# Attention and two MLPs on one core: gate, value and w2_in by Strassen's seven block products, one phase per product, tiles between phases through DRAM

## The edit

A product C = A B with A (weights) and B (tokens) cut in 2 x 2 blocks is made from seven block products instead of eight (Strassen's scheme in Winograd's form). A group is two 128-feature blocks by two chunks of 384 tokens by the 512 features of the sum, halved: seven products of 6 matmuls with 384 columns, 42 matmuls where there were 48. GpSimd makes the four sums of weight blocks and the four of token blocks, in fp32, before they are split in high and low parts. P1 is copied out of PSUM by ScalarE, P2 is added onto it there; P4 and P3 are added in PSUM onto banks that VectorE has read; five VectorE sums a group give the four output blocks. w_out and w2_out stay plain products.

Each product now runs over all tokens before the next begins: gate and value (36 groups), w_out (36 steps), w2_in (24 groups), w2_out (48 steps). The hidden tiles are stored to DRAM (u_mid, g_mid) and loaded again by the phase behind. PSUM is used as two sets of four banks by alternate groups. In w2_in's phase the minimum of the exponential moves from VectorE to GpSimd. The loops over pairs of heads and over chunks are written out.

```diff
--- before.py
+++ after.py
...
+        u_mid = nc.dram_tensor("u_mid", (NF1, P, TOK), FP32, kind="Internal").ap()
+        g_mid = nc.dram_tensor("g_mid", (NF2, P, TOK), FP32, kind="Internal").ap()
...
+        BSHAPE = [P, 7, KH, CH]
+        with ExitStack() as s:
+            B_f = [sb(f"B_f{c}", BSHAPE, FP32, s) for c in range(NC)]
+        with ExitStack() as s:
+            w2_f = sb("w2_f", [P, NF2, DM], FP32, s)
+        with ExitStack() as s:
+            w2_lo = sb("w2_lo", [P, NF2, DM], FP32R, s)
+        B_lo = [sb(f"B_lo{c}", BSHAPE, FP32R) for c in range(NC)]
...
+        RAW = (((0, 1)), ((6, 2)))
+        def raw_block(chunk, kh):
+            return B_f[chunk // 2][:, RAW[chunk % 2][kh], :, :]
+        PRODUCTS = {"P1": (0, 0, 0, True), "P6": (4, 4, 1, True), "P7": (5, 5, 2, True), "P5": (3, 3, 3, True),
+                    "P2": (1, 1, 0, False), "P4": (2, 6, 2, False), "P3": (6, 2, 3, False)}
+        ORDER = ("P1", "P6", "P7", "P5", "P2", "P4", "P3")
+        ORDER_0 = ("P1", "P6", "P7", "P2", "P4", "P5", "P3")
+        SUMS = ("U2", "X1", "C22", "C21", "C12")
...
+        def group(g):
+            if g < G1:
+                return 2 * (g // (2 * NC)) + g % 2, (g // 2) % NC
...
+            def load_u(s):
+                ch, pair = divmod(s, NP1)
+                e = NC * pair + ch // 2
+                sp.wait_ge(mid_out[e % 2], 16 * (e // 2 + 1))
+                if s >= EARLY + NS:
+                    sp.wait_ge(out1_done, s - NS + 1)
+                landed = step_slot(u_in_early, u_in, s)
+                src = u_mid[2 * pair:2 * pair + 2, :, ch * CH:(ch + 1) * CH].rearrange("f p t -> p f t")
+                sp.dma_start(step_slot(early_f, u_f, s)[:, :, :], src).then_inc(landed, 16)
...
+            def load_w2(first, end, landed):
+                for f in range(first, end):
+                    sp.dma_start(w2_f[:, f, :], w2_out[f * P:(f + 1) * P, :]).then_inc(landed, 16)
+            def load_g(s):
+                ch, pair = divmod(s, NP2)
+                g3 = NC * pair + ch // 2
+                sp.wait_ge(mid_out[g3 % 2], 16 * (NE // 2 + g3 // 2 + 1))
+                if s >= NS:
+                    sp.wait_ge(out2_done, s - NS + 1)
+                src = g_mid[2 * pair:2 * pair + 2, :, ch * CH:(ch + 1) * CH].rearrange("f p t -> p f t")
+                sp.dma_start(g_f[s % NS][:, :, :], src).then_inc(g_in[s % NS], 16)
...
+            for g3 in range(G3):
+                p, c = divmod(g3, NC)
+                if c == 0 and p < NP2 - 2:
+                    load_a(NM1 + p + 2)
+                if g3 > 0:
+                    store_g(g3 - 1)
+                if g3 == G3 - 4:
+                    sp.wait_ge(prod_done, 7 * (last_group(NM1 + NP2 - 3) + 1))
+                    for s in range(NS):
+                        load_g(s)
+                if g3 >= G3 - 2:
+                    sp.wait_ge(prod_done, 7 * (G1 + g3))
+                    first, end = ((0, W2_0), (W2_0, NF2))[g3 - (G3 - 2)]
+                    load_w2(first, end, w2_in_done[g3 - (G3 - 2)])
+            store_g(G3 - 1)
...
+            def a_add(m, i):
+                A = A_f[m % NA]
+                if i == 0:
+                    gp.wait_ge(a_in[m % NA], 64 * (m // NA + 1))
+                if i >= 2:
+                    gp.wait_ge(a_sums, 4 * m + i)
+                to, x, y, op = ((3, 6, 2, ALU.add), (5, 0, 6, ALU.subtract), (4, 3, 0, ALU.subtract),
+                                (6, 1, 4, ALU.subtract))[i]
+                gp.tensor_tensor(A[:, to, :, :], A[:, x, :, :], A[:, y, :, :], op).then_inc(a_sums, 1)
...
+            def b_add(bi, i):
+                A = B_f[bi % NC]
+                if i == 0 and bi < NC:
+                    gp.wait_ge(x_done, HP * ((2 * CH * (bi + 1) - 1) // S + 1))
+                elif i == 0:
+                    gp.wait_ge(y1_out, 4 * (bi - NC + 1))
+                if i >= 2:
+                    gp.wait_ge(b_sums, 4 * bi + i)
+                to, x, y = ((3, 6, 0), (5, 2, 6), (4, 2, 3), (6, 1, 4))[i]
+                gp.tensor_tensor(A[:, to, :, :], A[:, x, :, :], A[:, y, :, :], ALU.subtract).then_inc(b_sums, 1)
...
+                elif n == 9:
+                    b_add(0, 2 * h)
+                    b_add(0, 2 * h + 1)
+                    gp.wait_ge(b_sums, 2 * h + 2)
+                elif n == 10 and h == 0:
+                    b0_to_hi(0)
+                    b0_to_hi(1)
+                elif 10 <= n <= 12:
+                    at = 2 * (n - 10) + h - 1
+                    b0_to_hi(at + 2)
+                    b0_to_lo(at)
+                    gp.wait_ge(b_lo_pool, at + 1)
+                elif n == 13:
+                    b0_to_lo(5 + h)
+                    gp.wait_ge(b_lo_pool, 6 + h)
+                elif n == 14:
+                    b_add(1, 2 * h)
+                    b_add(1, 2 * h + 1)
+                    gp.wait_ge(b_sums, 4 + 2 * h + 2)
...
+            def times(e, at, out_of, i):
+                gp.wait_ge(sums_done, sums_by(2 * e + i, out_of))
+                tile = mid[e % 2][:, at[0], at[1], :]
+                src = {"C22": sum_x, "C21": sum_c, "C12": sum_u}[out_of][i][:, :]
+                gp.tensor_tensor(tile, src, tile, ALU.mult).then_inc(mul_done, 1)
+            WHERE = {"C22": (1, 1), "C21": (1, 0), "C12": (0, 1)}
...
+            for bi in range(NC, 2 * NC):
+                if bi == 2 * NC - 1:
+                    for i in range(8):
+                        a_add(NM1 + i // 4, i % 4)
+                for i in range(4):
+                    b_add(bi, i)
...
+            for g3 in range(G3):
+                p, c = divmod(g3, NC)
+                for i, (f, h) in enumerate(((1, 1), (0, 0), (1, 0), (0, 1))):
+                    gp.wait_ge(e_done, 4 * g3 + i + 1)
+                    tile = mid[g3 % 2][:, f, h, :]
+                    gp.tensor_scalar(tile, tile, 1.0, -1.0, ALU.min, ALU.add).then_inc(em_done, 1)
...
-            def hidden1(slots, dst, c, par, f):
-                for kt in range(KD):
-                    x_lo = X_lo[:, kt, bass.ds(c * CH, CH)]
-                    for i, (part, x) in enumerate(((0, x_hi[par][:, kt, :]), (1, x_hi[par][:, kt, :]), (0, x_lo))):
-                        last = pe.matmul(dst[:, 0:CH], in_cols(slots, part, kt, f), x,
-                                         start=(kt == 0 and i == 0), stop=(kt == KD - 1 and i == 2))
-                return last
...
+            def product(g, what):
+                m, c = group(g)
+                a, b, at, opens = PRODUCTS[what]
+                if what == "P1":
+                    if m < 2:
+                        pe.wait_ge(a_lo_pool, 2 * m + 2)
+                    else:
+                        pe.wait_ge(a_lo_done, 2 * (m - 2) + 2)
+                    bi = c if g < G1 else NC + c
+                    if bi == 0:
+                        pe.wait_ge(b_lo_pool, 7)
+                    else:
+                        pe.wait_ge(b_lo_done, 7 * bi)
+                    if 2 <= g < G1:
+                        pe.wait_ge(c11_used, g - 1)
+                    elif g >= G1 + 2:
+                        pe.wait_ge(elu_done, 4 * (g - 2 - G1) + 2)
+                    if g >= 2:
+                        pe.wait_ge(sums_done, 5 * (g - 1))
+                    if G1 <= g < G1 + 2:
+                        pe.wait_ge(y1_out, 2 * (NCH - 1 + g - G1))
+                elif what == "P2":
+                    pe.wait_ge(p1_out, g + 1)
+                elif what == "P4":
+                    pe.wait_ge(sums_done, sums_by(g, "X1"))
+                elif what == "P3":
+                    pe.wait_ge(sums_done, sums_by(g, "C22"))
+                j = m % NA
+                order = [(k, x, y) for k in range(KH) for x, y in ((A_hi, B_hi), (A_lo, B_hi), (A_hi, B_lo))]
+                for i, (k, x, y) in enumerate(order):
+                    closes = i == len(order) - 1
+                    last = pe.matmul(bank(g, at), x[j][:, a, k, :], y[c][:, b, k, :],
+                                     start=(opens and i == 0), stop=closes, skip_group_check=not opens)
+                last.then_inc(prod_done, 1)
...
+            def out1_step(s):
+                ch, pair = divmod(s, NP1)
+                if pair == 0:
+                    if ch < 2:
+                        pe.wait_ge(c11_used, G1 - 1 + ch)
+                        pe.wait_ge(sums_done, 5 * (G1 - 1 + ch))
+                    else:
+                        pe.wait_ge(y1_out, 2 * (ch - 1))
+                pe.wait_ge(u_lo_done, s + 1)
+                hi, lo = step_slot(early_hi, u_hi, s), step_slot(early_r, u_lo, s)
+                for i in range(2):
+                    f = 2 * pair + i
+                    if ch == 0:
+                        pe.wait_ge(wo_lo_done, f + 1)
+                    for d in range(KD):
+                        at = (4 * (ch % 2) + d) * BANK
+                        cols = slice(d * P, (d + 1) * P)
```

(164 more changed lines are left out.)

903 lines of the change are left out of this document (465 added, 438 removed).

## The computation

```python
def _attn_ref(q, k, v):
    B, H, S, D = q.shape            # 4, 8, 576, 64
    scores = (1.0 / np.sqrt(D)) * np.matmul(q, k.transpose(0, 1, 3, 2))
    pos = np.arange(S)
    mask = pos[:, None] // 64 >= pos[None, :] // 64
    scores = np.where(mask, scores, -1000000000.0)
    scores = scores - np.max(scores, axis=-1, keepdims=True)
    attn = np.exp(scores)
    attn = attn / (np.sum(attn, axis=-1, keepdims=True) + 1e-09)
    return np.matmul(attn, v)

def _moe_ref(x, w_gate, w_val, w_out):      # 512 x 1536, 512 x 1536, 1536 x 512
    g = x @ w_gate
    silu = g * (1.0 / (1.0 + np.exp(-g)))
    val = x @ w_val
    return silu * val @ w_out

def _moe2_ref(x, w_in, w_out):              # 512 x 2048, 2048 x 512
    h = x @ w_in
    g = np.where(h > 0.0, h, np.exp(np.minimum(h, 0.0)) - 1.0)
    return g @ w_out

def reference(**kwargs):
...
    attn_out = _attn_ref(**attn_kwargs)
    x = attn_out.transpose(0, 2, 1, 3).reshape(B * S, H * D)    # 2304 x 512
    x = _moe_ref(x=x, **moe_kwargs)
    return _moe2_ref(x=x, **moe2_kwargs)
```

## Baseline

| | |
|---|---|
| time, median of 3 | 1110.58 us (1108.0 to 1112.06) |
| profiled execution: span | 1106.8 us |
| PE (TensorE matmul) busy | 1092.4 us, 99% |
| DVE (VectorE) busy | 509.7 us, 46% |
| ACT (ScalarE) busy | 439.8 us, 40% |
| POOL (GpSimd) busy | 230.2 us, 21% |
| share of PE in the chain that ended last | 95% |
| DMA | 51.47 MB, 18,528 instructions in all |

### Its profile

One profiled execution on the slowest core, in us unless ns is written; L12 is line 12 of the kernel. 1 busy time (PEld: TensorE's weight loads), 2 busy tenths in 40 slices (PEclk: granted clock), 3 DMA queues, 4 the chain that ended last, 5 costly groups with the idle time before them and its releaser, 6 DMA issues.

```text
span 1106.8 us, 18528 instructions
## 1 busy us (share of the span) xinstructions
PE 1092.4 (99%) x6434; PEld 1027.2 (93%) x6434; DVE 509.7 (46%) x1035; ACT 439.8 (40%) x1061; POOL 230.2 (21%) x255
## 2 busy tenths in 40 slices
PE   8999999999999999999999999999999999999998
PEld 7899888988999999999999999889999999999997
DVE  7999999974223233232332232443333333333332
ACT  6999999974322121121121123532223222232212
POOL 4877555585400000000000004550000000000000
PEclk9999999999999999999999999999999999999999
DMA  7665555533200000000000002320000000000000
GB/s 171 152 156 128 128 123 121 116 98 107 95 1 1 1 1 1 1 2 1 1 1 1 1 20 77 105 77 16 14 1 29 1 29 0 0 28 0 29 1 28
DMA packets 111013, 51.47 MB, mean 47 GB/s; under 512 B 97968, under 2 KB 97968, under 8 KB 110960
## 3 DMA queue, kind: packets, MB, share of 16 engines
q1 hardware_dynamic: 110960, 50.73, 17.5%
HBM read 41.42 MB, written 4.72 MB: 42 GB/s over the span
## 4 chain that ended last, share of the span: by engine, by line
PE 95%; ACT 1%; DVE 1%; POOL 1%; DMA 1%; issue 1%; SPq 0%; ACTq 0%
PE ps_h L726 26%; PE ps_y L802 18%; PE ps_h L818 17%; PE ps_y L749 13%; PE ps_o L687 5%; PE ps_w L646 4%; PE ps_s L626 4%; PE ps_s L632 4%; PE ps_w L596 1%; PE ps_w L586 1%; PE ps_w L658 1%; PE ps_s L630 1%; POOL Wv L568 0%; DMA raw<-in_moe_w_val 0%; SPq L348 0%
## 5 line engine op out<-in xcount | busy, mean ns | idle before, releaser
L802 PE MATMUL ps_y<-Wo,Wg 128*128 128x512 f32 x648 | 161.6, 394 | 1.6 <-DVE Wg L1159 1.6
L1142 DVE TENSOR_TENSOR act_t<-ps_h,act_t 128x384 f32<-128x384 f32 x72 | 40.1, 558 | 263.4 <-ACT act_t L948 263.4
L993 ACT ACTIVATE act_t<-ps_h 128x384 f32<-128x384 f32 x96 | 47.2, 492 | 276.5 <-PE ps_h L818 274.2
L726 PE MATMUL ps_h<-x_hi,Wg 128*128 128x384 f32 x576 | 146.4, 335 | 2.9 <-POOL Wv L568 2.4
L1174 DVE TENSOR_SCALAR act_t<-act_t 128x384 f32<-128x384 f32 x96 | 37.2, 387 | 243.5 <-ACT act_t L993 243.5
L818 PE MATMUL ps_h<-x_hi,Wv 128*128 128x384 f32 x576 | 147.3, 336 | 0.0
L726 PE MATMUL ps_h<-x_hi,Wv 128*128 128x384 f32 x576 | 146.2, 334 | 0.4 <-issue 0.4
L749 PE MATMUL ps_y<-u_hi,Wo 128*128 128x384 f32 x576 | 146.2, 334 | 0.1
L802 PEld LDWEIGHTS ps_y<-Wo,Wg 128*128 128x128 f32 x648 | 120.3, 188 | 24.9 <-DVE Wg L1159 2.9
L948 ACT ACTIVATE act_t<-ps_h 128x384 f32<-128x384 f32 x72 | 35.4, 491 | 246.6 <-PE ps_h L726 246.6
L818 PEld LDWEIGHTS ps_h<-x_hi,Wv 128*128 128x128 f32 x576 | 105.9, 188 | 6.1
(11 more groups left out here) (99 smaller groups left out, 1965.9 us busy)
## 6 DMA issues: line engine op xcount, KB each, us to landing
k_nat<-in_k SPq DMA_DIRECT2D x64, 128.0 KB, 2.5
q_nat<-in_q SPq DMA_DIRECT2D x64, 128.0 KB, 2.7
raw<-in_moe_w_out SPq DMA_DIRECT2D x28, 256.0 KB, 2.7
o_sum<-o_both SPq DMA_DIRECT2D x31, 144.0 KB, 2.3
v_nat<-in_v SPq DMA_DIRECT2D x32, 128.0 KB, 2.3
raw<-in_moe_w_in SPq DMA_DIRECT2D x16, 256.0 KB, 2.4
out<-y_sb SPq DMA_DIRECT2D x5, 768.0 KB, 3.5
raw<-in_moe_w_gate SPq DMA_DIRECT2D x12, 256.0 KB, 2.9
```

The source lines that it names most:

```text
L726: last = pe.matmul(dst[:, 0:CH], in_cols(slots, part, kt, f), x, start=(kt == 0 and i == 0), stop=(kt == KD - 1 and i == 2))
L802: last = pe.matmul(ps_y[:, t * BANK:(t + 1) * BANK], g[f % NG][:, toks], w[part], start=(f == 0 and i == 0), stop=(f == NF2 - 1 and i == 2))
L993: act.activation(act_t[f % 2][:, :], ps_h[f % NG][:, 0:CH], ACT.Exp).then_inc(e_done, 1)
```

## Timing with the edit

Slower: a run takes 3.3% more time than it did.

The changed kernel is slower: 1146.62 us (1145.51 to 1148.8) against 1110.44 us, a ratio of 1.0327 with a 95% interval of 1.0306 to 1.0349.

The account below looks back on a forecast made before the run. The prediction took TensorE to bound all three MLP products: 1110.6 us less 62 us of removed matmuls, plus 26 us at the seams, less 3 us of earlier waits, gave 1072 us. It predicted 1073 us, range 1054 to 1096.

Parts of the forecast that it names:

- What bounds the kernel and what is removed: All three MLP products: TensorE sets the pace; 360 of 2,880 384-column products of gate, value and w2_in go, 62 us.
- In steady state the added work fits: Seven-product groups: matmuls take 7.3 us, VectorE at most 5.0 us, ScalarE and GpSimd less; the DRAM round trip is small.
- The costs at the seams: Time given back at w2_in's two ends, gate and value's first rounds, attention's end and first u tiles: 26 us together.
- 9 us at w2_in's start: The last token block is known late: GpSimd's block sums, ScalarE's high parts and VectorE's low parts cost about 9 us.
- 5 us before its end: End of w2_in: ScalarE waits for ten w2_out units before it serves the last w2_in group, 5 us.
- 5 us for late low parts in the first two rounds of gate and value: Gate and value's first two rounds: low parts come late, 5 us.
- 7 us for attention's end and the first tiles: Attention's end, GpSimd fuller in attention (16 us pairs get up to 7 us more), and first u tiles: 7 us.
- the sum of 1072 us: Whole kernel: 1110.6 - 62 + 26 - 3 = 1072 us, from matmuls saved, seams, and waits before.
- The stated way to slower: All 60 groups wait 1.3 us for a sum before P4 or P3 opens: 78 us, ending at 1150 us; slower 0.06.
- 3 us as waits of the kernel before: The kernel before had about 3 us of waits like those at the seams, subtracted in the sum.

## Looking back

### Why the prediction was wrong

The forecast was 1073 us; measured were 1146.6 us. The change took 360 matmuls, 62 us, off TensorE, and the kernel became 36 us slower. The main cause is the w2_in phase: one GpSimd instruction, the minimum of the exponential, takes 1547 ns, and with it the engines around TensorE close a loop of about 10 us a group, where the group's matmuls take 7.3 us. 24 such groups made the phase 260 us long, not 174. With a multiplication in the minimum's place the instruction took 517 ns, the phase 200 us and the kernel 1090.2 us (one run); with the ELU, the second MLP's activation, made without any minimum they took 204.5 and 1093.9 us.

Step by step:

**What bounds the kernel and what is removed: right.** TensorE was the bound, and a 384-column matmul is worth 0.173 us. With P1 computed twice in every group but the first, eight products again, gate and value's phase grew by 36 us, the full price of its 35 extra products. Behind its first rounds that phase keeps the forecast pitch: 579 matmuls in 100 us, as before.

**"In steady state the added work fits": this step failed.** The prediction counted VectorE at 5.0 us a group and said that GpSimd needs less. It never priced GpSimd's minimum; the instructions at hand, 624 ns for a 512-column multiply and add in the kernel before, would give about 0.5 us (an estimate by columns), and it took three times that. Four of them are 6.2 us, still under 7.3 us. So even the right price, set against the group's length as a sum per engine, would have looked harmless. What it missed is that the four form a loop with other engines, in which TensorE's matmuls are not what is waited for. One turn of GpSimd and of VectorE in the changed kernel (start, duration, engine, line; idle time before in brackets):

```profile
783.36 4.41 POOL L810 TENSOR_SCALAR mid<-mid 128x384 f32<-128x384 f32 x3 [4.09 <-ACT mid L1189]
788.01 1.71 POOL L810 TENSOR_SCALAR mid<-mid 128x384 f32<-128x384 f32 x1 [0.24 <-ACT mid L1189]
793.80 4.41 POOL L810 TENSOR_SCALAR mid<-mid 128x384 f32<-128x384 f32 x3 [4.08 <-ACT mid L1189]
```

```profile
789.75 0.56 DVE L1492 SCALAR_TENSOR_TENSOR mid<-sum_u,mid 128x384 f32<-128x384 f32 x1 [1.39 <-POOL mid L810]
790.23 1.08 DVE L1408 TENSOR_TENSOR A_lo<-A_f,A_hi 128x896 fp32r<-128x896 f32 x1
791.23 0.55 DVE L1403 TENSOR_TENSOR sum_u<-ps_m,sum_u 128x384 f32<-128x384 f32 x1
791.88 0.56 DVE L1403 TENSOR_TENSOR sum_x<-ps_m,sum_u 128x384 f32<-128x384 f32 x1
792.55 0.56 DVE L1403 TENSOR_TENSOR sum_x<-ps_m,sum_x 128x384 f32<-128x384 f32 x1
...
794.23 0.56 DVE L1403 TENSOR_TENSOR sum_c<-ps_m,sum_u 128x384 f32<-128x384 f32 x1 [1.12 <-PE ps_m L996]
795.33 0.85 DVE L1492 SCALAR_TENSOR_TENSOR mid<-sum_x,mid 128x384 f32<-128x384 f32 x1 [0.55 <-POOL mid L810]
796.79 0.56 DVE L1492 SCALAR_TENSOR_TENSOR mid<-ps_m,mid 128x384 f32<-128x384 f32 x1 [0.61 <-POOL mid L810]
797.26 0.55 DVE L1403 TENSOR_TENSOR sum_u<-ps_m,sum_u 128x384 f32<-128x384 f32 x1
```

Read it as a circle. Four minima in a row hold GpSimd from 783.36 to 789.72 us. VectorE waits for the last (1.39 us idle), finishes the ELU, makes a low part of weights (1.08 us, in some groups only), and only then, in the order of its queue, takes the next group's sums. ScalarE's exponential waits for the third of them, and GpSimd's first minimum for that: it stood idle 4.08 us. From 783.36 to 793.80 is 10.44 us, 6.1 of it minima; turns without the low part took 9.44 us (from 886.74 to 896.18). With 0.52 and not 1.55 us for each of the four, a turn of 10.44 would come to 6.3 us (an estimate), below the 7.3 us of the matmuls, and with the multiplication the loop indeed no longer showed: the phase took 200 us. TensorE's P4, one of the group's products, needs the second of these sums and waited for it 22 times in 24 groups. The loop is read from the trace; a run that only puts the next group's sums ahead of the ELU in VectorE's queue was not made.

**Waits were counted once, their second cost not at all.** TensorE's waits in this phase (684 to 944 us):

```profile
PE ps_m L996 <- DVE sum_x L1403: 38.7, 22, 6.1
PE ps_m L996 <- ACT sum_u L1169: 18.9, 8, 5.8
```

They sum to 57.6 us, which with 174 us makes 232, not 260. Most of the rest goes with the clock: its mean in the phase is 0.90, so for about 52 of 260 us the level was 1.2 and not 2.4 GHz. The spells of slow matmuls begin within about 1.5 us after a wait. Matmuls of 384 columns started 0.32 us apart in them (from 793.4 to 796.5 us, for one) and 0.173 us otherwise. Added up over the trace, starts that follow each other without a wait lie 22 us further apart than 0.173 us each. Another 5 us lie in the 30 waits themselves, which are counted from the end of the last matmul, 0.33 us after its start: 174 + 58 + 22 + 5 = 259 us. In the fastest version that phase has a mean clock of 0.98. In the kernel before, the clock stood at 1.00 in every window of the MLPs but the last. This is why the eighth product could be put back into w2_in's groups for nothing (259 us with it, 260 without): it took the place of 14 us of waits and won back 12 us from the clock.

**The costs at the seams: right in place, too small.** Forecast were 9 us at w2_in's start, 5 us before its end, 5 us for late low parts in the first two rounds of gate and value, 7 us for attention's end and the first tiles. With the ELU made without any minimum the waits came out near: 8.9 us and 5.4 us at w2_in's ends, two waits of 8.0 us together for the last low part; attention took 4 to 7 us longer in the variants' profiles, with two new waits of 1.2 us, and the first tiles of the w_out phase cost 2.8 us. But that kernel took 1093.9 us, 22 us more than the sum of 1072 us. Its w2_in phase took 204.5 us where 188 were forecast: 18 us of waits, 9 us by the clock behind them, 2 us of new starts. Its gate and value took 287.0 us where 1512 x 0.173 + 5 = 267 us follow from the forecast: TensorE waited 12.5 us, and its matmuls without a wait before them started 6 us further apart in total. So this term was too small as well, and again in good part because an idle us of TensorE cost more than itself.

Mending the seams gave these 22 us back. The last token block's parts rounded as each sum arrives, three of its low parts on GpSimd, and ScalarE's last copy of P1 ahead of the w2_out units: 1085.3 us. The high parts for the second and third round of gate and value made in ScalarE's idle time as well: 1076.3 us. The order at w2_in's start changed once more: 1071.1 us, 3.5% under the kernel before.

**The range and the other side.** The stated way to slower had all 60 groups wait 1.3 us each for a sum. It named the right wait, in the wrong measure: only the 24 groups of w2_in waited, 2.4 us each on average, and slower was put at 6%. That its 1150 us lie close to the measured time is luck: 60 times 1.3 us of waiting is not what happened. The forecast w2_in phase was 174 + 9 + 5 = 188 us; it took 260. These 72 us have the size of the whole gap between 1073 and 1146.6 us. Gate and value took another 19 us more than forecast. That the gap is not larger is owed to w_out and w2_out: together they took 348 us, where taking 2,880 x 0.173 us from the two MLPs' 860.7 us before leaves 362. Some 4 us of that lie in w2_out's 512-column matmuls, 0.227 us apart where it was 0.232; the forecast had 3 us as waits of the kernel before; the other 7 us stay open.

What was not tried: the unrolled loops of attention by themselves, and attention without the added GpSimd work. What attention lost is told apart only by the waits. Attention's end also moved between profiles of variants with the same attention code (245.3 to 248.2 us), so differences of 3 us between variants say little.

### What to carry to other kernels

When work moves to an engine, price that operation on that engine, by itself; the time of a neighbouring operation of the same shape is no price. Then follow one tile around: if engines in their queue order close a loop in which the bounding engine has no part, the sum of that loop's durations is to be held against the group's time, and not the busy sum of each engine. A saving on the bounding engine is worth its size only where that engine sets the pace; putting the saved work back shows, phase by phase, where that is. And a wait of TensorE can cost more than its length: here 58 us of waits made the phase 86 us longer, as the clock fell behind them.

### What the runs showed of the hardware

GpSimd's tensor_scalar on 128x384 fp32 took 517 ns with multiply and add, 1547 ns with minimum and add, 1549 ns with add and minimum. VectorE took 387 ns for minimum and add in the kernel before. "GPSIMD Engine Reference" of the Trainium skill (section 4.1, Engine selection) calls its one-input elementwise work roughly line-rate. The multiply, at 1.3 times VectorE's 387 ns, roughly agrees with that; the minimum, at four times, does not, and the measurement decides.

VectorE and GpSimd hinder each other on tiles in SBUF. A low part of 128x768 took VectorE 0.94 us in calm stretches, a sum of that size GpSimd 1.84 us. While GpSimd summed token blocks at the start of gate and value, four sums in 8.64 us, or 2.16 us each, VectorE's low parts took up to 2.44 us:

```profile
255.53 8.64 POOL L680 TENSOR_TENSOR B_f<-B_f 128x768 f32<-128x768 f32 x4 [7.87 <-DVE B_f L1435]
...
257.53 2.44 DVE L1414 TENSOR_TENSOR B_lo<-B_f,B_hi 128x768 fp32r<-128x768 f32 x1 [1.33 <-ACT B_hi L1177]
259.89 0.54 DVE L1422 TENSOR_TENSOR mid<-ps_m,mid 128x384 f32<-128x384 f32 x1
260.36 0.54 DVE L1403 TENSOR_TENSOR sum_c<-ps_m,sum_u 128x384 f32<-128x384 f32 x1
260.82 1.67 DVE L1414 TENSOR_TENSOR B_lo<-B_f,B_hi 128x768 fp32r<-128x768 f32 x1
```

The two lines between, which have one input in PSUM, kept their 0.54 us. "SBUF — State Buffer" of the Trainium skill (section Who interferes with whom) says that a VectorE instruction with two SBUF inputs contends with a GpSimd instruction that reads SBUF, because its second input comes through a read interface that the two share, and that one with at most one SBUF input, outside the two-port modes, does not. These lines agree in which instructions were held up; the shared interface itself is not seen in a trace.
